# When POOL makes the level masks of a triangular inversion: in the order of TensorE's products, or as soon as each buffer is free

## The diff under test

POOL's masks leave the places of the products that use them. Each one follows, in POOL's program, the step named in `MASKS_AFTER`: the level 1 halves follow the two `NA` evictions they need, level 2 follows the second of these, level 3 the second level 1 product, and from level 4 on a mask follows the product two levels below. The count by which PE waits for a mask is taken from the new order. Masks, buffers, and the other engines' programs are as before.

```diff
+MASKS_AFTER = {"GA1": ["1a"], "GA3": ["1b", "2"], "P1b": ["3"]}
+MASKS_AFTER.update({f"P{level - 2}": [f"{level}"] for level in range(4, LEVELS + 1)})
...
-        INV_AT = tally(inversion_order, {"pe": lambda s: True, "act": in_act, "dve": lambda s: not in_act(s),
-                                         "mask": lambda s: s[0] == "P"})
+        INV_AT = tally(inversion_order, {"pe": lambda s: True, "act": in_act, "dve": lambda s: not in_act(s)})
+        MASK_AT = {}
+        for c in range(-AHEAD, UNITS + 1):
+            for step, u in inversion_order(Unit(c), UNITS):
+                for mask in MASKS_AFTER.get(step, ()):
+                    MASK_AT[u.c, mask] = len(MASK_AT) + 1
...
-        def pm(u, step): return INV_AT["mask", u.c, step]
+        def pm(u, step): return MASK_AT[u.c, step[1:]]
...
-            def inv(step, u):
-                if step == "KT":
...
-                if step[0] != "P":
-                    return
-                level = int(step[1])
+            def masked(which, u):
+                level = int(which[0])
...
+            def inv(step, u):
+                if step == "KT":
...
+                for mask in MASKS_AFTER.get(step, ()):
+                    masked(mask, u)
```

More of the change, by code:

```diff
@@ L579, in prep @@
                     nc.gpsimd.tensor_tensor(small[:, 1, :], small[:, 0, :], powers[:, 0, :], ALU.pow).then_inc(s_len, 1)
-            def inv(step, u):
-                if step == "KT":
[L583 to L587, removed]
-                if step[0] != "P":
-                    return
-                level = int(step[1])
+            def masked(which, u):
+                level = int(which[0])
                 hs = slice(0, H)
                 if level == 1:
-                    half = "ab".index(step[2])
+                    half = "ab".index(which[1])
                     hs = slice(half * HH, (half + 1) * HH)
@@ L606, in inv @@
                 nc.gpsimd.tensor_tensor(Noff[:, u.par, level % 2, hs, :], NA[:, u.tri, hs, 0, :], mask, ALU.mult).then_inc(s_pm, 1)
+            def inv(step, u):
+                if step == "KT":
+                    pool.wait_ge(s_prep, prep_n(u, "kn"))
+                    if u.back(3).exists():
+                        pool.wait_ge(s_cmm, cmm(u.back(3), "KU"))
+                    nc.gpsimd.tensor_tensor(kc[:, u.tri, :, 0:D], kn[:, :, 0:D],
+                                            beta[:, u.par, :].unsqueeze(2).to_broadcast([P, H, D]), ALU.mult).then_inc(s_pkc, 1)
+                for mask in MASKS_AFTER.get(step, ()):
+                    masked(mask, u)
             def norm(step, u):
```

## The program it belongs to

```python
def _attn_ref(q, k, v, beta):
    k_n = k / (np.linalg.norm(k, axis=-1, keepdims=True) + 1e-06)
    for t in range(S):
        kt, vt, bt = (k_n[:, :, t], v[:, :, t], beta[:, :, t, None])
        y[:, :, t] = np.einsum('bhd,bhde->bhe', q[:, :, t], state)
        v_old = np.einsum('bhde,bhd->bhe', state, kt)
        state = state + bt[:, :, :, None] * np.einsum('bhd,bhe->bhde', kt, vt - v_old)
    ...
x = _moe_ref(attn_out as tokens)      # rms norm, (silu(x @ w_gate) * (x @ w_val)) @ w_out
return _moe2_ref(x)                   # mish(x @ w_in) @ w_out
```

## Where the time went without the edit

| what | value |
|---|---|
| median of 3 runs | 1335.44 us (1332.55 to 1337.24) |
| profiled execution: its time, its span | 1337.74 us, 1335.6 us |
| granted TensorE clock, mean | 0.984 |
| PE busy over the span | 1274.4 us (95%) |
| DVE busy | 605.4 us (45%) |
| ACT busy | 469.8 us (35%) |
| POOL busy | 453.2 us (34%) |
| PE busy from 120 to 300 us | 175.16 of 180 us |
| PE busy from 300 to 500 us | 196.67 of 200 us |
| PE busy from 500 to 700 us | 197.23 of 200 us |
| POOL busy from 300 to 500 us | 105.80 of 200 us |

### Its profile

How to read it: one execution, slowest core, us unless ns; L and a number is a source line. 1 busy time by engine, 2 the same in 40 slices (tenths; PEclk the granted TensorE clock), 3 DMA queues, 4 the chain that set the end, 5 groups by cost and what they waited for, 6 DMA issues and landing times.

```text
span 1335.6 us, 34781 instructions
## 1 busy us (share of the span) xinstructions
PE 1274.4 (95%) x15303; PEld 1133.3 (85%) x15303; DVE 605.4 (45%) x1094; ACT 469.8 (35%) x881; POOL 453.2 (34%) x292
## 2 busy tenths in 40 slices
PE   4678999999999999999999999999999999999998
PEld 2357899999999999999999999999888888888886
DVE  6555555555555555555555555534422121212111
ACT  2233333333333333333333333334523232323222
POOL 4545455545554455455545554500000000000000
PEclk9688999999999999999999999999999999999999
DMA  4220000000100000000000010004200000000000
GB/s 130 77 90 1 26 21 26 26 26 26 26 26 26 26 26 26 26 26 15 19 26 20 26 26 20 14 14 166 85 24 24 24 24 24 25 24 24 1 24 24
DMA packets 40324, 44.36 MB, mean 33 GB/s; under 512 B 6000, under 2 KB 34288, under 8 KB 39792
## 3 DMA queue, kind: packets, MB, share of 16 engines
q1 hardware_dynamic: 40176, 42.15, 10.4%
HBM read 32.70 MB, written 9.44 MB: 32 GB/s over the span
## 4 chain that ended last, share of the span: by engine, by line
PE 88%; DVE 7%; issue 2%; POOL 1%; ACT 1%; DMA 1%; SPq 0%; ACTq 0%; DVEq 0%; POOLq 0%
PE bank L1097 20%; PE bank L1135 15%; PE bank L1150 15%; PE bank L1110 9%; PE bank L985 8%; PE bank L1048 3%; PE bank L1061 3%; PE bank L1014 2%; PE bank L1016 2%; PE bank L1058 2%; PE bank L1000 2%; PE bank L1039 2%; PE bank L1067 2%; DVE Pm L830 1%; DVE Tm L825 1%
## 5 line engine op out<-in xcount | busy, mean ns | idle before, releaser
L606 POOL TENSOR_TENSOR Noff<-NA,const 128x1024 f16<-128x1024 f32 (+1 forms) x192 | 362.3, 1904 | 250.8 <-DVE NA L815 246.3
L930 DVE TENSOR_TENSOR g_lo<-gg,g_hi 128x512 fp32r<-128x512 f32 x96 | 66.5, 692 | 277.8 <-ACT gg L740 277.6
L1097 PE MATMUL bank<-xT_hi,wv_hi 128*128 128x128 f16 x864 | 157.9, 219 | 1.9 <-DVE hid_lo L879 1.9
L1097 PE MATMUL bank<-xT_hi,wg_hi 128*128 128x128 f16 x864 | 159.0, 220 | 0.0
L1097 PE MATMUL bank<-xT_lo,wg_hi 128*128 128x128 f16 x864 | 158.5, 219 | 0.0
L1097 PE MATMUL bank<-xT_hi,wg_lo 128*128 128x128 f16 x864 | 158.4, 219 | 0.0
L1110 PE MATMUL bank<-hid_hi,wo_hi 128*128 128x128 f16 x864 | 157.3, 219 | 0.6 <-DVE hid_lo L879 0.6
L1097 PE MATMUL bank<-xT_lo,wv_hi 128*128 128x128 f16 x864 | 157.6, 219 | 0.0
L1097 PE MATMUL bank<-xT_hi,wv_lo 128*128 128x128 f16 x864 | 157.6, 219 | 0.0
L1110 PE MATMUL bank<-hid_lo,wo_hi 128*128 128x128 f16 x864 | 157.1, 219 | 0.0
L1110 PE MATMUL bank<-hid_hi,wo_lo 128*128 128x128 f16 x864 | 157.1, 219 | 0.0
(11 more groups left out here) (111 smaller groups left out, 2861.3 us busy)
## 6 DMA issues: line engine op xcount, KB each, us to landing
stage<-w_out SPq DMA_DIRECT2D x7, 768.0 KB, 4.6
k_raw<-k_tok SPq DMA_DIRECT2D x24, 192.0 KB, 2.4
kqT<-q_col SPq DMA_DIRECT2D x48, 96.0 KB, 2.4
v_raw<-v_tok SPq DMA_DIRECT2D x24, 192.0 KB, 3.4
x_col<-x2T SPq DMA_DIRECT2D x24, 192.0 KB, 2.0
xt_lo<-x_col SPq DMA_DIRECT2D x6, 768.0 KB, 4.5
out_col<-ot SPq DMA_DIRECT2D x6, 768.0 KB, 3.3
stage<-w_in SPq DMA_DIRECT2D x3, 1024.0 KB, 6.5
```

The costliest lines, as they stand in the source:

```text
L606: nc.gpsimd.tensor_tensor(Noff[:, u.par, level % 2, hs, :], NA[:, u.tri, hs, 0, :], mask, ALU.mult).then_inc(s_pm, 1)
L930: nc.vector.tensor_tensor(g_lo[:, x.f % 4, :], gg[:, x.f % 2, :], g_hi[:, x.f % 4, :].bitcast(F32), ALU.subtract).then_inc(s_glo, 1)
L1097: mm = nc.tensor.matmul(out[:, m * P:(m + 1) * P], w[:, k, f * P:(f + 1) * P], x[:, u.par, k, :], start=(k == 0 and i == 0), stop=(k == KT ...
```

## Measured

Slower: a run takes 1.6% more time than it did.

The changed kernel takes 1357.82 us (median of 4 runs, 1353.91 to 1360.3) against 1336.31 us before: a ratio of 1.0164, with a 95% interval from 1.013 to 1.0198. It is slower. Later runs of the kernel before, beside the experiments, gave 1336.86 us (26 runs, 1332.12 to 1345.16). The traced execution of the changed kernel took 1356.19 us, its span is 1354.2 us; 18.6 us longer than the span before.

The account below looks back on a forecast made before the run. The prediction took PE to bound the first phase: 22 slots x 0.85 us = 19 us lost, earlier masks gaining under 1 us, against 1335 us if nothing was held; forecast 1353 us, range 1332 to 1362.

Parts of the forecast that it names:

- earlier masks have almost nothing to give: First phase, 120 to 820 us: PE waited for a POOL mask once, 0.4 us, so earlier masks gain under 1 us.
- the first Tt would be freed without a gain: DVE's first Tt, 1.67 us beside a mask and 0.43 without, gets free of masks, but PE doesn't wait for it.
- a DVE operation of another form than Tt would be held like it: DVE's scaling of St, SBUF to SBUF, would start at 422.98 inside mask 3 and, if held, end near 424.25, not 423.4.
- the 0.28 given to no change: Chance of a time within 0.3%; strongest way not slower: POOL doesn't hold the scaling (one tensor, fp32), time stays 1335 us.
- the hold: Mask 3 holds DVE's scaling of St, so Pm and PE's T2 come 0.85 us later in a slot.
- The count, 22 slots: Chain and first half coincide in 22 slots, in each of which the 0.85 us would be lost.
- the forecast sum, 19 us: First phase: 22 slots x 0.85 us of later Pm and T2 = 19 us.
- The worst case: Mask 4, ready by then, also goes ahead of DVE's scaling: time far longer, no size stated, given little weight.

## Review

### Why the prediction was right, and what it sized a little wrong

The forecast was 1353 us, slower, with a range from 1332 to 1362; the kernel took 1357.82 us, 1.64% more than before.

The main cause: the new order puts POOL's level 3 mask right behind the second Tt (the second half of level 1's `Noff` plus identity), where DVE scales St, the state of the recurrence, on its way to Pm, the evicted product that PE awaits; and the mask holds that scaling. It takes 1.20 instead of 0.42 us, PE's wait for Pm grows from 0.59 to 1.34 us in each slot, and the slot from 35.63 to 36.42 us. With mask 3 put off until the scaling was done, and the order of the masks else the new one, the kernel took 1339.6 us, 1.0019 of before (0.9997 to 1.0041), and the scaling 0.42 us. With mask 3 alone moved, the scaling took 1.20 us and the slot 36.4 us (the kernel 1349.25 us, with a shorter start-up in its trace). With the scaling left out where its factor is 1, the two orders had slots of the same length, 35.17 and 35.18 us, and the kernels took 1332.05 (new order) and 1328.96 us.

Point by point:

- That earlier masks have almost nothing to give was right. The prediction put their gain at under 1 us, because before the change PE had waited for a mask for 0.4 us between 120 and 820 us. After it, no wait for a mask is left from 120 to 840 us, and that is all that the earlier masks brought in this stretch.
- That the first Tt would be freed without a gain was right: 1.67 us became 0.43, and with mask 3 put off, where Tt is free too, the slot is as long as before.
- That a DVE operation of another form than Tt would be held like it was right; before the result no row showed the scaling beside a mask. This was the weakest step, and the 0.28 given to no change was its price. The Trainium skill, on its page "SBUF — State Buffer", section "Who interferes with whom", states that GpSimd shares a pair of SBUF ports with VectorE, and that a tensor_scalar in a 2-port mode, or an operation with two SBUF inputs beside a GpSimd instruction that reads SBUF, is blocked until a GpSimd instruction that started first is over, while one with at most one SBUF input, outside those modes, isn't. The traces agree on whom a mask holds: Tt at 1.67, kn (the normalized keys) at 1.99 and the scaling at 1.20 us, each with its inputs in SBUF, and not Pm, which reads PSUM and takes 0.69 us inside a mask. They don't agree on POOL's power operation on 128x8 values, which reads SBUF too: it ran from 426.18 to 427.83 us in the changed kernel, and Tt, from 426.93, took its 0.43 us. There the measurement decides. That a port is what they share, and that the scaling runs in a 2-port mode, no run here shows.
- The term that was mis-sized is the hold: 0.85 us was forecast, 0.78 measured. The sum let the mask start as the second Tt ends and the scaling end 0.4 us after the mask, that is, start afresh. With mask 3 alone moved, the mask starts at 419.09 us, 0.15 after the end of Tt at 418.94, and ends at 421.22; the scaling ends at 421.43, 0.21 us later, about half of its own 0.42. The two errors partly cancel, so that the term came out as near as it did is in part luck.
- The count, 22 slots, was right: 21 scalings grew by 0.78 us, and one, in the start-up, by 0.2 (16.7 us in all).
- So the forecast sum, 19 us, stands against 16.7 us of hold in the trace. The rest of the trace's 18.6 us arose in the start-up: at the chain's third unit the changed kernel was 2.9 us behind, of which the first two holds are 1.0. The medians differ by 21.5 us; single runs of one kernel differ by 6 us and more. What of that remainder belongs to the change stays open: with mask 3 put off, the start-up in the trace was 1.1 us behind and the median 2.7 us above, an excess that can't be told from none.
- The worst case, that mask 4 would go ahead of the scaling as well, did not come: masks 3 and 4 ran back to back from 430.21 to 434.55 us, and the scaling was over at 432.56, inside that stretch.

### What to carry to other kernels

Before work on an engine off the critical path is moved to "as soon as possible", look at what stands beside it in its new place, not only at what waits for it: here a mask that nobody had waited for met an operation of 0.42 us on the path to a product that PE awaits, and held it. In a kernel with a fixed rhythm such a meeting comes back in every slot: mask 3, started by a semaphore that DVE raises a little before, met the scaling in 22 of 24 units, and in the old order a mask had met the first Tt in 20 of 24 just as regularly, for 1.67 instead of 0.43 us, at no cost, because PE didn't wait for that one. If such work has slack, tie its start to the end of the operation that it would hold; that one wait took the kernel back to the time before.

### What the runs showed of the hardware that was not expected

- A held operation ends about 0.21 us after the mask that held it, though it takes 0.42 us alone; Tt, too, had ended at 420.22 us where the masks ended at 419.93, 0.29 us later, with 0.43 us alone. With kn it is 0.41 us (432.85 and 433.26) of 0.55. Part of the operation's time seems to pass while it is held; what passes, no run shows.
- A DVE operation that waits goes ahead of the next mask, even where the masks stand back to back: the trace has mask 3 until 432.34 us, mask 4 from 432.30 to 434.55, and the scaling, held by mask 3, ended at 432.56. Mask 4 took 2.25 us there, where a mask takes 2.13, and the block of the two 4.34 us, where it took 4.22 with nothing there to hold.
- A hold off the path cost nothing in a slot: kn took 1.99 instead of 0.55 us in nearly every slot, also with mask 3 put off, where the slots were as long as before, 35.63 us.
- Not every POOL instruction holds: Tt, which a mask stretched to 1.67 us, took 0.43 us inside a power operation of POOL on 128x8 values that lasted 1.65 us; in the changed kernel's trace none of the 19 that began inside one, from 100 to 850 us, took longer.
